# Spreading the first expert matrix's loads, sums and roundings over the attention rounds of a fused kernel

## The diff under test

Loads: keys and queries of the third tile (number 2) are started before the sink values and all values; tile 3's keys and queries before the values of tile 1; the first half of the first expert matrix before the values of tile 2, the second half after the keys and queries of tile 4, instead of both after the inverse sums of tiles 0 and 1. POOL: the weight sums go from rounds 7 to 10 to rounds 5, 7, 9, 10; the low parts from rounds 12 to 17 to rounds 11, 13, 15 (first half) and 24, 25, 26 (second half); all four token sums are on POOL, in rounds 17, 19, 21, 22, where two were on POOL (17, 18) and two on VectorE (20, 21). ScalarE: high parts from rounds 11 to 16 to 9, 11, 14 to 17, the first part no longer waiting for the sums; high parts of the tokens from 21 to 23 to 18, 20, 23. VectorE: low parts of the tokens from 22, 23 to 19, 21. The sink values' work moves to rounds 3, 4, 6 and 8.

```diff
@@ loads (SyncE)
             load_queries(1)
+            load_keys(2)
+            load_queries(2)
             for b in range(B):
                 sp.dma_start(v_first[:, b], v[b, :, 0:SINK, :]).then_inc(v_first_landed, 16)
             load_values(0)
-            load_keys(2)
-            load_queries(2)
-            load_values(1)
             load_keys(3)
             load_queries(3)
+            load_values(1)
+            load_parts(w1_raw, 0, 0, w1_landed)
             load_values(2)
...
+                if t == 1:
+                    load_parts(w1_raw, 0, 2, w1_landed)
...
-                if t in (2, 3):
-                    load_parts(w1_raw, 0, 2 * (t - 2), w1_landed)
-                elif t in (5, 6):
+                if t in (5, 6):
                     load_parts(w2_raw, 1, 2 * (t - 5), w2_landed)
@@ POOL, in round i
-                if i in (3, 2 * TPB + 2):
-                    lower_values(i // TPB // 2)
-                if i == 9:
+                if i in (4, 8):
+                    lower_values(i // 4 - 1)
+                if i == 4:
                     spread_values(1)
-                if 7 <= i < 11:
-                    sum_weights(0, i - 7)
-                if 12 <= i < 18:
-                    first_lo(*divmod(i - 12, 3))
+                if i in (5, 7, 9, 10):
+                    sum_weights(0, (5, 7, 9, 10).index(i))
+                if i in (11, 13, 15):
+                    first_lo(0, (11, 13, 15).index(i))
+                elif ND <= i < ND + 3:
+                    first_lo(1, i - ND)
                 if i % 2 == 0 and 0 <= (i - 6) // 2 < T - 4:
                     normalise((i - 6) // 2)
-                if i in (17, 18):
-                    sum_tokens(0, i - 17)
+                if i in (17, 19, 21, 22):
+                    sum_tokens(0, (17, 19, 21, 22).index(i))
@@ ScalarE
-                act.wait_ge(w1_summed, 4 * (s + 1))
+                if part:
+                    act.wait_ge(w1_summed, 4 * (s + 1))
+                else:
+                    act.wait_ge(w1_landed, 16 * (s + KC))
...
-                if i in (2, 2 * TPB + 1):
-                    b = i // TPB // 2
+                if i in (3, 6):
+                    b = i // 3 - 1
...
-                if 11 <= i < 17:
-                    first_hi(*divmod(i - 11, 3))
-                if 21 <= i < 24:
-                    tokens_hi(0, i - 21)
+                if i in (9, 11, 14, 15, 16, 17):
+                    first_hi(*divmod((9, 11, 14, 15, 16, 17).index(i), 3))
+                if i in (18, 20, 23):
+                    tokens_hi(0, (18, 20, 23).index(i))
@@ VectorE
-                if i in (20, 21):
-                    sum_tokens(i - 18)
-                if 22 <= i < 24:
-                    tokens_lo(0, i - 22)
+                if i in (19, 21):
+                    tokens_lo(0, (19, 21).index(i))
```

More of the change, by code:

```diff
@@ L1029, in copy_inverse @@
                 nc.vector.tensor_copy(inverse[rows, t % 2], sums_bank[rows, 0:P]).then_inc(inverse_copied, 1)
[L1031 to L1039, removed]
             def route():
```

## What the kernel has to compute

```python
# attention: 2 batches, 8 heads, 768 positions, head size 64; 4 sink keys and a window of 128
scores = q @ k.T / 8;  scores = where(is_sink | in_window, scores, -1e9)
a = exp(scores - max);  a = a / (sum(a) + 1e-9);  x = a @ v            # x: 1536 tokens x 512
# mixture of 4 experts, all of them for every token
p = domain_probs / (domain_probs.sum(-1) + 1e-9)
for e in range(4):
    h = maximum(x @ w1[e], 0);  out += p[:, e:e+1] * (h @ w2[e])       # w1[e] 512x1024, w2[e] 1024x512
# gated layer
h = out @ w_in;  g = h * cos(h);  return g @ w_out                     # w_in 512x2048, w_out 2048x512
```

## The kernel as it stood

| what | value |
|---|---|
| time, median of 3 runs | 851.36 us |
| profiled execution, its own time | 850.49 us |
| its span in the trace | 848.8 us |
| PE, POOL, DVE, ACT busy, share of the span | 98%, 64%, 54%, 54% |
| granted TensorE clock, all 40 slices | 9 (90% or more of full speed) |
| chain that ended last, PE's share of the span | 89% |
| one block sum of the weights on POOL (128x512) | 1.26 us |
| low part on POOL, 128x512 and 128x768 | 1.27 and 1.81 us |
| one block sum of the tokens on POOL (128x768) | 1.82 us |
| one block sum of the tokens on DVE (chain of waits) | 0.81 us |

### Profiler output for the unedited kernel

How to read it: one execution, slowest core, us unless ns; L and a number is a source line. 1 busy time by engine, 2 the same in 40 slices (tenths; PEclk the granted TensorE clock), 3 DMA queues, 4 the chain that set the end, 5 groups by cost and what they waited for, 6 DMA issues and landing times.

```text
span 848.8 us, 13631 instructions
## 1 busy us (share of the span) xinstructions
PE 833.9 (98%) x4590; PEld 743.1 (88%) x4590; DVE 461.5 (54%) x949; ACT 458.7 (54%) x987; POOL 543.5 (64%) x411
## 2 busy tenths in 40 slices
PE   8999999999999999999999999999999999999998
PEld 6776889989988988998998998998898998898996
DVE  5878733433523438533433433348757758846756
ACT  6687734334334336523523523536767869767863
POOL 4699696566476785675475575867385399585450
PEclk9999999999999999999999999999999999999999
DMA  9784321311221220231131131121120230520201
GB/s 170 188 199 113 96 96 54 100 50 50 100 65 49 86 95 5 100 100 51 51 100 50 50 99 50 51 100 35 65 100 9 92 100 0 175 99 9 92 1 75
DMA packets 73251, 67.29 MB, mean 79 GB/s; under 512 B 40704, under 2 KB 46944, under 8 KB 73184
## 3 DMA queue, kind: packets, MB, share of 16 engines
q1 hardware_dynamic: 73184, 66.42, 25.8%
HBM read 62.96 MB, written 3.19 MB: 78 GB/s over the span
## 4 chain that ended last, share of the span: by engine, by line
PE 89%; POOL 5%; issue 3%; DVE 1%; ACT 1%; SPq 1%; DMA 0%; POOLq 0%; ACTq 0%; DVEq 0%
PE scores L1399 11%; PE scores L1403 11%; PE scores L1401 11%; PE scores L1431 10%; PE scores L1429 10%; PE scores L1427 10%; PE bank L1429 5%; PE bank L1431 5%; PE bank L1427 5%; PE bank L1399 3%; PE bank L1401 3%; PE bank L1403 3%; POOL weights_t L520 1%; POOL x_t L568 1%; POOL w_lo L594 1%
## 5 line engine op out<-in xcount | busy, mean ns | idle before, releaser
L594 POOL TENSOR_TENSOR w_lo<-w_raw,w_hi 128x512 fp32r<-128x512 f32 x96 | 128.6, 1349 | 174.5 <-ACT w_hi L729 174.4
L1399 PE MATMUL scores<-x_hi,w_hi 128*128 128x384 f32 x528 | 177.8, 337 | 0.1
L1403 PE MATMUL scores<-x_hi,w_lo 128*128 128x384 f32 x528 | 176.8, 335 | 0.0
L1401 PE MATMUL scores<-x_lo,w_hi 128*128 128x384 f32 x528 | 176.6, 334 | 0.0
L601 POOL TENSOR_TENSOR w_lo<-w_raw,w_hi 128x1024 fp32r<-128x1024 f32 x48 | 116.2, 2428 | 61.9 <-ACT w_hi L739 61.9
L739 ACT ACTIVATE w_hi<-w_raw 128x1024 fp32r<-128x1024 f32 x48 | 50.8, 1058 | 185.5 <-PE scores L1431 185.5
L1431 PE MATMUL scores<-w_hi,h_lo 128*128 128x512 f32 x384 | 149.7, 390 | 0.0
L1429 PE MATMUL scores<-w_lo,h_hi 128*128 128x512 f32 x384 | 149.7, 390 | 0.0
L1427 PE MATMUL scores<-w_hi,h_hi 128*128 128x512 f32 x384 | 149.4, 389 | 0.0
L1160 DVE SCALAR_TENSOR_TENSOR acc<-scores,probs,acc 128x512 f32<-128x512 f32 x56 | 41.8, 749 | 116.6 <-PE scores L1431 116.5
L1399 PEld LDWEIGHTS scores<-x_hi,w_hi 128*128 128x128 f32 x528 | 99.1, 188 | 2.4 <-issue 1.6
(11 more groups left out here) (132 smaller groups left out, 1549.5 us busy)
## 6 DMA issues: line engine op xcount, KB each, us to landing
w_raw<-in_moe_w_dram SPq DMA_DIRECT2D x30, 1024.0 KB, 5.0
w_raw<-in_moe_w_in_dram SPq DMA_DIRECT2D x8, 1024.0 KB, 4.9
w_raw<-in_moe_w_out_dram SPq DMA_DIRECT2D x8, 1024.0 KB, 5.1
v_nat<-in_v_dram SPq DMA_DIRECT2D x12, 256.0 KB, 3.2
norm<-routing_dram SPq DMA_DIRECT2D x24, 128.0 KB, 3.2
out_dram<-acc SPq DMA_DIRECT2D x12, 256.0 KB, 4.2
k_nat<-in_k_dram SPq DMA_DIRECT2D x11, 256.0 KB, 4.0
q_nat<-in_q_dram SPq DMA_DIRECT2D x11, 256.0 KB, 5.1
```

The lines of the kernel that those rows point to most:

```text
L594: nc.gpsimd.tensor_tensor(w1_slots(w1_lo, h % 2, part), w1_part(h % 2, part), w1_slots(w1_hi, h % 2, part).bitcast(F32), ALU.subtract)\
L1399: nc.tensor.matmul(target[:, 0:HALF], w1_hi[:, i, slot, d], x_hi[:, n - 1, d], start=first and d == 0, stop=False, skip_group_check=True)
L1401: nc.tensor.matmul(target[:, 0:HALF], w1_hi[:, i, slot, d], x_lo[:, n - 1, d], start=False, stop=False, skip_group_check=True)
L1403: last = nc.tensor.matmul(target[:, 0:HALF], w1_lo[:, i, slot, d], x_hi[:, n - 1, d], start=False, stop=d == 1, skip_group_check=True)
```

## Measured

Run time stayed within half a per cent, down by 0.25%.

The changed kernel takes 849.88 us (median of 20 runs, 847.34 to 852.35), the kernel before 851.75 us in the runs beside it (median of 20, 850.65 to 853.45). The ratio is 0.9975, 95% interval 0.9966 to 0.9985: 1.9 us faster, where 8.0 were forecast, and outside the range. Its runs spread over 5 us, those of the kernel before over 2.8. The profiled execution of the changed kernel took 851.2 us, one of the longest of the 20; its span is 849.5 us against 848.8, so the two traces show a gain and a loss of like size, and both have to be found.

What follows compares the result with a forecast made beforehand. Prediction: VectorE bounds the rounds to about 31 us, POOL from 31 to 73 us. Gains of 7.1, 0.3 and 1.2 us, minus 0.6, make 8.0: 851.4 minus 8.0 is 843.4 us, range 840.5 to 847.0.

Steps and rivals of the forecast that it cites:

- VectorE would be the next limit, at 3.2 us a round: Attention rounds, half-tiles 6 to 17: with VectorE's load the limit again, 11 rounds take about 3.2 us each, 3.84 before.
- the fullest: From 31 to 73 us: POOL is the fullest engine, 37.25 of 42.00 us, with VectorE at only 32.12.
- The 7.1 us forecast for eleven rounds: Rounds from half-tile 6 to 17: they shrink from 42.3 to 35.2 us, a gain of 7.1 us.
- to where POOL waits anyway: Three low parts on POOL, 4.35 us, leave the attention rounds for a place where POOL waits anyway.
- POOL's 4.33 us wait for the first matrix could be loaded away: First stretch of rounds: starting the first expert matrix earlier takes away 3 to 4 us; about 1 us may stay.
- tile 2's keys would be worth 1.2 us: Early rounds: the third tile's keys, landing at 10.58 us, land about 1.2 us earlier, and VectorE waits for them.
- later values and new collisions: A deduction of 0.6 us from the forecast gain, for values landing later and new collisions.
- the later rounds would give 0.3 us: Rounds after the eleven from half-tile 6 to 17: they give 0.3 us.
- The way in which it could have ended slower: Early rounds starved by 512 KB taken ahead, POOL stalled: 4 us lost, later token sums taking the rest; about 855 us, chance 0.02.

## Review

### Why the prediction was wrong, and where it was right

The prediction was 843.4 us, and 849.88 us were measured: 1.9 us won in place of 8.0. The main cause is in two parts. Up to the first expert product, which ends the attention rounds, only 4.4 us were won, because TensorE's own list of 3.4 us a round lay right under the limit that the change took away, and not VectorE's shorter one. And part of that was given back behind the rounds, where TensorE waited 3.04 us for the second matrix' low part on POOL: in the traces 5.0 us with the slower clock behind the wait, and 1.8 to 2.3 us in the medians of the kernels without it.

- **That VectorE would be the next limit, at 3.2 us a round, was the step that failed first.** One tile on TensorE adds up to 6.79 us (scores, three kinds of turns, values, sinks), and in every kernel with the full list, the one before included, the turns of keys from tile 5 to tile 6 stand 6.78 or 6.79 us apart. With eight value matmuls taken out of each half-tile that has a previous tile, in a kernel that also has tile 8's product ahead of the low parts, that period fell to 5.91 us. The profile before had it: TensorE busy for 18.71 of 19.00 us from 12 to 31 us, more than VectorE's 17.95, and for 37.75 of 42.00 us from 31 to 73 us, more than POOL's 37.25, which the prediction called the fullest. It had only 4.25 us of idle time there, so about that much could be won (an estimate, as busy times of matmuls are modelled). The 7.1 us forecast for eleven rounds were 4.5 (3.84 to 3.43 us a round). TensorE alone sets the pace up to 55 us; from there to 70 us the chain of waits runs through SyncE's loads and stores of inverse sums, with POOL waiting 3.84, 2.32 and 0.98 us for them, though TensorE is still busy for 17.57 of the 18.00 us to 73 us. What a shorter list on SyncE would give was not tried.
- **That moving three low parts behind the rounds costs nothing, "to where POOL waits anyway", was the second failed step.** POOL did wait there before, 2.66 and 2.84 us for the inverse sums of tiles 10 and 11. But those loads wait for tile 8's product, which waits for the low parts now ahead of it: product of tile 8, load for tile 10, store and load for tile 11, its product, low part of the second matrix, TensorE. The product began 4.58 us behind the first expert product before the change and 10.42 us behind it after: 4.55 us for two low parts, and 1.29 us because POOL ended its rounds that much later behind the first product. The low part was begun at 103.69 us before the change and its matmuls at 108.07; now it is begun at 104.56 and needed at about 103.7. With tile 8's product put first the kernel took 847.57 us, with the low part put ahead of tile 11's product 848.05 us, and both traces have no wait; the changed kernel takes 849.88 us. From the first expert product to the end both take 760.2 us and the changed kernel 765.3. With the three low parts put back in the rounds the wait was gone too, but the rounds grew by 2.4 us and the kernel took 849.56 us.
- **The wait also costs clock.** After 3 us without matmuls the granted clock was 0.66 on average over 5 us, and the same matmuls took 1.73 us longer in the profiled execution. That was not in the prediction. Of the changed kernel's 20 runs, ten have a mean granted clock of 0.998 or less, with a median of 850.9 us, and ten one of 0.999 or more, with a median of 848.4; the eight runs of the two kernels in which only the order behind the rounds was mended all have 1.000. But kernels whose trace has no such wait have runs at 0.998 or less too: 14 of 20 of the kernel before, 3 of 10 with the low parts back in the rounds, 1 of 4 with the new loads alone. So how much of the spread is due to this wait is not shown.
- **That POOL's 4.33 us wait for the first matrix could be loaded away was right.** With nothing but the new order of loads the kernel took 847.71 us, 3.9 us less than before, and the wait was gone. So the rearranged sums, roundings and token sums gained nothing that the medians show: the whole change is 2.2 us slower than its loads alone (medians of 20 and 4 runs), and with tile 8's product put first it is level with them.
- **That tile 2's keys would be worth 1.2 us was mis-sized.** They were copied at 10.97 us in place of 11.32. Their load was started only 0.97 us earlier, as it has to wait until its buffer, that of tile 0's keys, is free. Tile 4's keys were started at 15.69 us in place of 13.88, with 512 KB of the first matrix ahead of them, and TensorE waited 0.75 us for them; tile 5's keys were turned at 28.49 us in place of 27.88. So this start lost 0.6 us where the prediction gave it 1.2 and took off 0.6 for "later values and new collisions". The size is not firm: with the same order of loads, tile 5's keys were turned anywhere from 27.60 to 30.38 us in the other traces with the full list.
- **That the later rounds would give 0.3 us came out on TensorE alone.** From half-tile 17 to 23 POOL cuts the weights every 3.51 us in place of 3.23, but the first expert product, which does not wait for the last of these cuts, stands 16.36 us behind half-tile 17's cut in place of 16.70: 0.34 us won. The three terms on the way there are then -0.5 us for the start, 4.5 and 0.3, or 4.4 us in all.
- The way in which it could have ended slower, values and keys starved early on, shows only in that small delay at the start.

### What to carry to other kernels

Before taking a limit away, add up each other engine's own list for one round from the rows, TensorE's first: the gain ends at the longest of them. Idle time of an engine that works in order is free only for work that goes behind what starts the transfers it waits for; ahead of it, the work delays the wait's own cause. When a change has several parts, time the cheapest alone: here the reordered loads by themselves won 3.9 us and the whole change 1.9, by the medians.

### What the runs showed that was not expected

- A VectorE step of 0.2 us can take 1.1 to 1.9 us beside POOL. Two rows of VectorE's timeline in round 5, of the changed kernel and of the one with tile 8's product put first, the same step on 128x48 elements, while POOL forms its first sum of the matrix:

```profile
24.32 0.29 DVE L1047 TENSOR_TENSOR probs<-probs_in,probs_sum 128x48 f32<-128x48 f32 x1
```

```profile
24.36 1.67 DVE L1050 TENSOR_TENSOR probs<-probs_in,probs_sum 128x48 f32<-128x48 f32 x1
```

  One of the small steps took 1.11 us with the second matrix' low part moved ahead of tile 11's product, and 1.91 with the low parts back in the rounds. With the new loads alone, which keep that sum in round 7, and with that sum moved to round 6, all were under 0.3 us. Where a step was held, the next tile's keys came 0.6 to 1.3 us later. It goes the other way too: the cut of the turned weights took 1.35 us at 85.72 us instead of 0.64, beside a low part of the tokens on VectorE (85.36 us). The Trainium skill, page "GPSIMD Engine Reference", section "1. Specifications", says that POOL shares its SBUF interfaces with VectorE and that VectorE's instructions with two SBUF inputs contend; the slow step above has two, so the trace agrees there. The step that took 1.91 us has one tensor input; the page names a 2-port mode of VectorE as well, and the trace does not show whether that step ran in it. Which of two steps side by side is held, and when, the runs don't settle.
- The rounds are a metronome once TensorE is the limit: from tile 5's keys to tile 6's it is 6.78 us both in the changed kernel, which turned tile 5's at 28.49 us, and with the low parts back in the rounds, where they were turned at 30.38. That delay of 1.89 us stands unchanged at tile 11's keys (67.61 and 69.50 us). Such delays would fit a part of the spread of several us from run to run; no run here shows it.
